# Scores of a later tile in one group of eight heads over four banks, and the second batch's value sums turned five steps earlier

### What is the reference?

```python
# attention, per batch and head (block 32, window 16)
k_sum = k.reshape(B, H, nb, 32, D).max(axis=3)
v_sum = v.reshape(B, H, nb, 32, D).mean(axis=3)
scores_l = scale * q @ k.T          # kept where |i - j| < 16
scores_s = scale * q @ k_sum.T + log(32)
a = softmax(concat([scores_l, scores_s]))
x = a @ concat([v, v_sum])          # then heads side by side: 1536 x 512
# network 1
xn = x / rms(x) * rms_g
x = (silu(xn @ w_gate) * (xn @ w_val)) @ w_out    # 512 -> 1536 -> 512
# network 2
r = relu(x @ w_in)                                # 512 -> 2048 -> 512
out = (s * r * r + b) @ w_out2
```

### What was edited?

The scores of all eight heads of tiles 4 to 11 are issued at offset 0, the second four into the banks `turns` and `attn_out`. The wait between the groups goes; waits that free the two other banks come ahead of the group. VectorE masks head pairs 2 and 3 from those banks. The second batch's value sums are turned at step 36, and so placed at step 37, before tile 6 (base 39) writes its scores into `attn_out`.

```diff
--- before.py
+++ after.py
@@ -48,7 +48,7 @@
     WARM, MASKS, SETUP = 1, 10, 13
     ZEROS = 4
 
-    S_AT, M_AT, E_AT = (0, 2), (0, 1, 2, 3), (1, 2, 3, 4)
+    S_AT, M_AT, E_AT = 0, (0, 1, 2, 3), (1, 2, 3, 4)
     I_AT, N_AT, WINDOW_AT, T_AT, PV_AT = (3, 5), (3, 3, 5, 5), 8, (5, 6, 7, 8), 10
     SQ_AT, XG_AT, RED_AT, ONES_AT, EPS_AT, POW_AT, SPREAD_AT = 10, 11, 11, 12, 12, 12, 14
     XN_AT, HI_AT, LO_AT = 15, 15, 16
@@ -56,7 +56,7 @@
     BASES = ((7, 23, 39, 55), (3, 19, 35, 51), ())
     K_AT = (29, 31, 32, 36)
     FIRST_FULL = ((5, 4), (14, 5))
-    VSUM_AT, V_TURN_AT = (1, 3), 41
+    VSUM_AT, V_TURN_AT = (1, 3), 36
 
     with ExitStack() as ctx:
         def sem(name):
@@ -373,14 +373,20 @@
 
             def attention_steps(c, s):
 
-                for g in range(2):
-                    for tau in at_step(c, s, S_AT[g]):
-                        if g == 0 and tau % TILES == 0 and c > 0:
-                            pe.wait_ge(rows_dve, 2 * c)
-                            pe.wait_ge(rows_act, 2 * c)
-                        pe.wait_ge(masked, NPAIR * tau + 2 * g)
-                        pe.wait_ge(xn_ready, tau)
-                        scores(tau, g, SC)
+                for tau in at_step(c, s, S_AT):
+                    if tau % TILES == 0 and c > 0:
+                        pe.wait_ge(rows_dve, 2 * c)
+                        pe.wait_ge(rows_act, 2 * c)
+                    pe.wait_ge(masked, NPAIR * tau)
+                    pe.wait_ge(xn_ready, tau)
+                    pe.wait_ge(xg_ready, tau)
+                    pe.wait_ge(pT_even, 2 * tau)
+                    pe.wait_ge(pT_odd, 2 * tau)
+                    if tau == PER_B:
+                        pe.wait_ge(v_sums_placed[0], 2)
+                        pe.wait_ge(v_sums_placed[1], 2)
+                    scores(tau, 0, SC)
+                    scores(tau, 1, (PT, O))
                 for tau in at_step(c, s, ONES_AT):
                     mean_squares(tau)
                 for tau in at_step(c, s, SPREAD_AT):
@@ -875,7 +881,7 @@
 
                 for j in range(NPAIR):
                     for tau in at_step(c, s, M_AT[j]):
-                        mask_pair(tau, j, SC)
+                        mask_pair(tau, j, SC if j < 2 else (PT, O))
                 for g in range(2):
                     for tau in at_step(c, s, I_AT[g]):
                         invert_sums(tau, g)
```

### Where does the old version spend its time?

The page is one execution under the profiler, slowest core; times in us unless marked ns, Lnnn a source line. Parts: engine busy times, 40 slices in busy tenths (PEclk is TensorE's granted clock), DMA queues, the critical chain, the costliest instruction groups (busy, mean ns, idle before and its releaser), DMA issues.

```text
span 649.2 us, 8786 instructions
## 1 busy us (share of the span) xinstructions
PE 641.6 (99%) x3240; PEld 525.5 (81%) x3240; DVE 382.1 (59%) x673; ACT 206.7 (32%) x508; POOL 181.2 (28%) x248
## 2 busy tenths in 40 slices
PE   8899999999999999999999999999999999999998
PEld 5689887878888887878788888888888888888886
DVE  7988687665677323675765467722466653477510
ACT  4864344532344002453534134400122210244100
POOL 5842431443211111324313321111211122211110
PEclk9999999999999999999999999999999999999999
DMA  9862622243233435233122422343432234133201
GB/s 302 255 186 66 219 66 87 74 125 101 95 97 98 129 98 167 83 94 108 49 74 65 152 71 98 96 138 96 131 104 90 68 107 141 69 98 98 97 1 65
DMA packets 29850, 70.70 MB, mean 109 GB/s; under 512 B 8176, under 2 KB 10864, under 8 KB 29808
## 3 DMA queue, kind: packets, MB, share of 16 engines
q1 hardware_dynamic: 28368, 67.52, 33.4%
q10 hardware_dynamic: 1440, 2.62, 1.1%
HBM read 66.98 MB, written 3.15 MB: 108 GB/s over the span
## 4 chain that ended last, share of the span: by engine, by line
PE 94%; DVE 2%; POOL 1%; issue 1%; ACT 1%; DVEq 0%; POOLq 0%
PE mlp L350 22%; PE mlp L351 22%; PE mlp L352 22%; PE scores L461 3%; PE scores L460 3%; PE scores L462 3%; PE scores L293 2%; PE turns L312 2%; PE attn_out L461 2%; PE turns L461 2%; PE attn_out L462 2%; PE turns L460 2%; PE attn_out L460 2%; PE turns L462 2%; PE attn_out L328 1%; POOL probs L1047 1%
## 5 line engine op out<-in xcount | busy, mean ns | idle before, releaser
L760 DVE TENSOR_TENSOR w_lo<-w_raw,w_hi 128x1024 fp32r<-128x1024 f32 x108 | 149.5, 1388 | 90.4 <-POOL w_hi L1074 90.4
L1074 POOL TENSOR_SCALAR w_hi<-w_raw 128x1024 fp32r<-128x1024 f32 x108 | 118.1, 1097 | 287.4 <-PE mlp L352 199.5
L350 PE MATMUL mlp<-x_hi,w_hi 128*128 128x512 f32 (+1 forms) x512 | 197.9, 387 | 0.0
L351 PE MATMUL mlp<-x_lo,w_hi 128*128 128x512 f32 (+1 forms) x512 | 192.8, 377 | 0.0
L352 PE MATMUL mlp<-x_hi,w_lo 128*128 128x512 f32 (+1 forms) x512 | 192.8, 376 | 0.0
L350 PEld LDWEIGHTS mlp<-x_hi,w_hi 128*128 128x128 f32 x512 | 96.4, 188 | 19.9 <-issue 3.4
L352 PEld LDWEIGHTS mlp<-x_hi,w_lo 128*128 128x128 f32 x512 | 96.3, 188 | 17.8
L351 PEld LDWEIGHTS mlp<-x_lo,w_hi 128*128 128x128 f32 x512 | 96.5, 188 | 15.9
L1047 POOL TENSOR_SCALAR probs<-probs,row_inv 128x184 f32<-128x184 f32 x96 | 44.2, 478 | 83.9 <-DVE row_inv L800 83.9
L861 DVE SCALAR_TENSOR_TENSOR elem<-elem,s_col 128x512 f32<-128x512 f32 x48 | 43.4, 909 | 34.6 <-ACT elem L636 34.6
L350 PE MATMUL mlp<-hid_hi,w_hi 128*128 128x512 f32 x144 | 58.2, 404 | 0.0
(11 more groups left out here) (123 smaller groups left out, 789.6 us busy)
## 6 DMA issues: line engine op xcount, KB each, us to landing
w_raw<-in_w_up SPq DMA_DIRECT2D x60, 512.0 KB, 3.5
w_raw<-in_w_down SPq DMA_DIRECT2D x24, 512.0 KB, 3.5
w_raw<-in_w_down SPq DMA_DIRECT2D x24, 384.0 KB, 3.0
kT<-in_k_t SPq DMA_DIRECT2D x8, 400.0 KB, 5.2
qT<-in_q_t SPq DMA_DIRECT2D x12, 256.0 KB, 4.5
v_all<-in_v_t SPq DMA_DIRECT2D x8, 384.0 KB, 6.5
out<-elem ACTq DMA_DIRECT2D x10, 256.0 KB, 2.1
v_a<-in_v_win SPq DMA_DIRECT2D x12, 128.0 KB, 3.4
```

The source lines that it names most:

```text
L350: pe.matmul(acc, wh, hi, start=first, stop=False)
L351: pe.matmul(acc, wh, lo, start=False, stop=False)
L760: dve.tensor_tensor(w_lo[n % RING][:, :, :], w_raw[n % RING][:, :, :], w_hi[n % RING][:, :, :].bitcast(F32), ALU.subtract).then_inc(w_lo_r ...
L1074: pool.tensor_scalar(w_hi[n % RING][:, :, :], w_raw[n % RING][:, :, :], 1.0, 0.0, ALU.mult, ALU.add).then_inc(w_hi_ready, 1)
```

### What were the times without the change?

| | |
|---|---|
| median of 3 runs | 650.97 us (650.7 to 651.46) |
| the profiled execution, its own time | 650.99 us |
| its span | 649.2 us |
| TensorE busy | 641.6 us, 99% |
| VectorE busy | 382.1 us, 59% |
| ScalarE busy | 206.7 us, 32% |
| GpSimd busy | 181.2 us, 28% |
| DMA | 70.7 MB, 109 GB/s in the mean |

### What happened to the run time?

Run time stayed within half a per cent, down by 0.43%.

The changed kernel took **648.23 us** in the median of 6 runs (647.97 to 648.84), the kernel before 651.12 in 6 runs (650.7 to 651.46): a ratio of 0.9957, 95% interval 0.9944 to 0.997. That is 2.89 us less, where 3.33 was forecast, and inside the stated range. The profiled executions stand at 650.99 and 648.18 us.

The account below looks back on a forecast made before the run. TensorE, busy 99% of the span, was taken to bound the kernel. Terms -3.26 (merged groups), -0.13 (wait) and +0.06 (turn) sum to -3.33, so 650.99 becomes 647.7 us, range 646.9 to 649.0.

Parts of the forecast that it names:

- The bound: Whole kernel: TensorE is busy 99% of the span, the others 59% or less, so only time on TensorE's queue counts.
- Two groups become one: Scores of tiles 4 to 11: one group at 1.65 us replaces two at 1.03, 0.41 less per tile, -3.26 us in all.
- The wait of the second group: Tile 11's second scores group no longer waits for VectorE's first two masks: -0.13 us; a few hundredths at tile 4 not counted.
- The turn: Value sums' four transposes, moved from step 41 to 36, cost 0.45 us alone instead of 0.39 behind scores: +0.06 us.
- The added waits: Further waits ahead of each later tile's scores group are already satisfied and cost 0; upper end 0.7 us in all.
- The cover of the placed sums: Tile 6's new wait for ScalarE's copies, done about 105.0, is hidden behind VectorE's scaling of tile 5, with 1.1 us left.
- A start paid again at the changeover: Rival at the merged group's fifth pair: 0.84 us comes back, 648.5 (chance 0.05), or the whole 0.41, 650.9 (chance 0.03).
- Unhidden weight loads: Rival in the longer scores group: loads of 0.187 us stand ahead of their products, each added pair costs 0.34; 653.6 us, chance 0.03.
- The gain lost to a wait: Rival at tile 11: one more split of weights on VectorE loses 1.17 us, 648.9; two such places 650.0; chance 0.05.
- My step on masks 2 and 3: VectorE gets its third mask some 0.9 us sooner, against TensorE's 0.41, so probabilities are ready no later than before.
- signs of being right: One 16-record group per later tile, 2.10 us between products, less VectorE waiting, transposes alone at step 36, tile 6's group within 1.2.
- signs of being wrong: A gap of 0.26 or more after the eighth record, idle time before L293 from ScalarE or VectorE, or a clock under full.

Follow-up runs that it names:

- apart: The changed kernel with the second four heads issued two steps later again, into the other two banks without a wait; 650.92 us, ratio 0.9998 to the kernel before.
- four_groups: The changed kernel with each later tile's scores in four groups, one head pair each, at four steps in a row, masks at offsets 1, 1, 3, 3; 660.51 us.
- turn_only: The kernel before with the value sums turned at step 36 instead of 41 and nothing else; 651.46 us, ratio 1.0007.
- more_waits: The changed kernel with 16 further, long satisfied waits ahead of each later tile's scores; 647.92 us against 651.29 before.
- one_signal: The changed kernel with both counts of the scores signal given by the group's last matmul, so VectorE starts its masks later; 648.34 us in one run.

### Why was the prediction right, and where it was off?

**The bound** was right: time on TensorE's queue came off the run, and no other engine's busy time moved by more than 0.4 us.

**Two groups become one.** The mechanism was right and so was nearly all of the size: 0.41 per tile forecast, 2 x 1.024 - 1.652 = 0.396 measured. This is shown both ways: apart takes the gain back with the four banks and the earlier turn in place, and four_groups pays the fixed part twice more. What the sum lacked is the tail, which I had not counted as a part of a group's cost: 59 ns behind the merged group against 20 + 20 behind the two, 0.02 per tile. The term of -3.26 thus measured 8 x 0.396 - 8 x 0.019 = 3.02.

**The wait of the second group:** 0.13 at tile 11 as forecast, and the few hundredths at tile 4, left out, were 0.04.

**The turn:** +0.06 forecast, 0.066 in its own cost and some 0.05 in the distances behind it, 0.12 by turn_only. It costs so little because a group of transposes, with 128 rows, has almost no fixed part: three of them cost 0.339 at 0.109 apart, which leaves 0.01 where a scores group has 0.40. What makes the two kinds differ was not tested.

Together: 3.02 + 0.17 - 0.12 = 3.07, against 3.10 in the run of products. The forecast of 3.33 was too high by 0.24 of tails and rounding (0.41 for 0.404 of fixed part, and 8 ns of a merged group). The rest, 0.2 between the 3.10 and the 2.89 of the medians, was not traced. It is within what the opening does: the start of the products moved by 1.1 between profiled executions.

**The added waits** at nothing were right, shown by more_waits with eight more wait instructions a tile. **The cover of the placed sums** held: 1.0 us left, 1.1 forecast.

**The rivals.** A start paid again at the changeover is excluded by the row of the fifth pair, 135.35, on pace. Unhidden weight loads are excluded by 8 to 24 records on one line of 0.155 a pair; that they overlap in the same rows is seen in the products too, which use all 128 rows: their loads take 0.188, at a distance of 0.227. The rule of the Trainium skill (TensorE: Matmul & The Clock Gate, "The mechanism"), that a load overlaps a running matmul only in another row group, disagrees with this kernel. The prediction quotes half of that section: by its other half a load for the background weight buffer, too, is pulled ahead of running matmuls, and no run here contradicts that. The gain lost to a wait didn't come, though tile 11's group still starts close behind tile 10's scaling. My step on masks 2 and 3, that probabilities are ready no later than before, held, but one_signal shows how little was to spare: 0.6 us later at the first mask costs 0.38.

**The signs.** Of the signs of being right all came, with VectorE's waiting at 11.8 of 19.0, but one: tile 6's group starts 1.61 behind the end of tile 5's scaling (105.56 to 107.17), where at most 1.2 was expected. It isn't late, since it started at 107.17 before too. Tiles 4 and 5 had saved 0.78, less the opening's 0.29, and VectorE's scaling ended 0.52 sooner by it; on TensorE the turn, which now stands between, took 0.49 with its wider distances. I hadn't set the turn between the two. None of the signs of being wrong came.

**Open:** what makes the tail. It isn't the waits, the signal, or VectorE's start; it changes with the count of records, but the same count has different tails too (four_groups, and 28 ns instead of 20 behind tile 11's second group of eight in turn_only). Nothing here tells whether it's the queue's supply of instructions. Open too is what the 0.40 is: the runs show that it is paid once per group of scores, not what in the array or the queue takes it.

### What carries over to other kernels?

On a TensorE that is never idle, price an insertion by the distance between the product before it and the second one behind it, and split that into a pace per record and a part paid once per group; here 0.40 of 1.03 us was paid once, and merging groups saved just that. Measure it for each kind of group: transposes had only 0.01 to save. Free the banks that merging needs by work with slack (five steps earlier for a small turn cost 0.1 us), but leave the early signal to the consumer in place. Where gains are some tenths of a per cent, compare from the first steady product to the last: openings moved by 1.1 us between executions whose opening code is the same.

### What was not expected of the hardware?

- Products behind a group of small matmuls do not return to their distance of 0.227 at once. The sum of what they lose over the next sixteen was 20, 29, 60, 41 and 20 ns behind 8, 12, 16, 20 and 24 records of scores, the same at each of tiles 5 to 11; what sets it is open.
- Waits on TensorE's queue were executed mostly 2 to 4 us ahead of the matmuls behind them, 0.106 apart, and 16 further satisfied ones cost nothing.
- Pairs of half-height matmuls in two row groups went at 0.155 us a pair, with a weight load of 0.187 for each record, across changes of heads and of banks, up to 24 records.
